# Second expert assignment moved into the first expert pass, with rows written to pages of their expert

**Trace summary.** The page is one execution under the profiler, slowest core; times in us unless marked ns, Lnnn a source line. Parts: engine busy times, 40 slices in busy tenths (PEclk is TensorE's granted clock), DMA queues, the critical chain, the costliest instruction groups (busy, mean ns, idle before and its releaser), DMA issues. The chain is left out here.

```text
span 1982.4 us, 37107 instructions
## 1 busy us (share of the span) xinstructions
PE 1468.8 (74%) x11346; PEld 1184.2 (60%) x11347; DVE 1168.6 (59%) x2780; ACT 663.5 (33%) x781; POOL 580.0 (29%) x640
## 2 busy tenths in 40 slices
PE   2669979322125445469999999990869999999997
PEld 0223357211114334468888888880448999999996
DVE  0124323466766656775767778766956666666663
ACT  0111112355930000004445656563024444444442
POOL 1000000000940000013445666654024444444442
PEclk8779989555555555559999999995979999999999
DMA  9745466688630011011112222321001111111100
GB/s 188 247 179 183 169 200 222 193 294 271 226 112 23 21 41 42 3 58 32 48 46 68 89 87 92 106 77 55 0 25 46 48 47 45 42 42 46 42 29 4
DMA packets 81434, 188.00 MB, mean 95 GB/s; under 512 B 11391, under 2 KB 46870, under 8 KB 79570
## 3 DMA queue, kind: packets, MB, share of 16 engines
q1 hardware_dynamic: 63842, 140.77, 21.6%
q0 software_dynamic: 17536, 46.48, 7.9%
HBM read 137.66 MB, written 53.74 MB: 97 GB/s over the span
## 5 line engine op out<-in xcount | busy, mean ns | idle before, releaser
L1318 PE MATMUL two_psh<-two_xT,up_high 128*128 128x256 f16 x1472 | 361.9, 275 | 0.9 <-DVE two_xT L1448 0.9
L1335 PE MATMUL two_psy<-down_high,two_hT 128*128 x1472 | 360.6, 273 | 0.8 <-DVE two_hT L1439 0.8
L1335 PE MATMUL one_psy<-down_high,one_hT 128*128 (+1 forms) x1280 | 317.5, 276 | 0.7 <-DVE one_hT L1439 0.7
L1318 PE MATMUL one_psh<-one_xT,up_high 128*128 128x256 f16 x1280 | 316.7, 276 | 0.8 <-DVE one_xT L1448 0.8
L1067 POOL TENSOR_TENSOR up_low<-scaled,up_high 128x1024 f16<-128x1024 f32 (+1 forms) x32 | 69.3, 2167 | 507.1 <-ACT up_high L1062 507.0
L623 PE MATMUL greedy_psx<-greedy_reached,greedy_best_open 128*88 128x77 bf16 (+1 forms) x672 | 67.6, 272 | 185.4 <-DVE greedy_reached L694 185.4
L1318 PE MATMUL two_psh<-two_xT,up_low 128*128 128x256 f16 x736 | 202.5, 275 | 0.0
L1335 PE MATMUL two_psy<-down_low,two_hT 128*128 x736 | 200.9, 273 | 0.0
L1335 PE MATMUL one_psy<-down_low,one_hT 128*128 (+1 forms) x640 | 176.9, 276 | 0.0
L1318 PE MATMUL one_psh<-one_xT,up_low 128*128 128x256 f16 x640 | 176.5, 276 | 0.0
L623 PEld LDWEIGHTS greedy_psx<-greedy_reached,greedy_best_open 128*88 128x88 bf16 x672 | 55.6, 186 | 193.0 <-DVE greedy_reached L694 193.0
(11 more groups left out here) (273 smaller groups left out, 2941.1 us busy)
## 6 DMA issues: line engine op xcount, KB each, us to landing
stage<-in_moe_w SPq DMA_DIRECT2D x64, 1024.0 KB, 5.1
zr<-z_scratch SPq DMA_DIRECT2D x20, 512.0 KB, 3.8
u_scratch<-ut SPq DMA_DIRECT2D x20, 512.0 KB, 2.8
z_scratch<-zt SPq DMA_DIRECT2D x21, 480.0 KB
uc<-u_scratch SPq DMA_DIRECT2D x21, 480.0 KB
xt<-in_x SPq DMA_DIRECT2D x21, 468.0 KB
y_scratch<-yt SPq DMA_DIRECT2D x21, 468.0 KB
stage<-in_moe_w_turned SPq DMA_DIRECT2D x8, 1024.0 KB, 5.2
```

The lines of the kernel that those rows point to most:

```text
L1318: last = nc.tensor.matmul(psh[:, j, :], weights.up[a][:, bass.ds(e, 1), k * F + j * P:k * F + (j + 1) * P].rearrange("p o f -> p (o f)"), ...
L1335: last = nc.tensor.matmul(psy[:, q, 0:W], hT[s][:, a, j, q * P:(q + 1) * P], weights.down[b][:, bass.ds(e, 1), j, 0:W], start=(j == 0 and ...
```

**Starting point.**

| what | value |
|---|---|
| median of 3 runs | 1988.46 us |
| the profiled execution | 1984.26 us, span 1982.4 us |
| TensorE matmul busy | 1468.8 us (74%) |
| VectorE busy | 1168.6 us (59%) |
| ScalarE busy | 663.5 us (33%) |
| GpSimd busy | 580.0 us (29%) |
| mean DMA rate | 95 GB/s |

**Computes.**

```python
def reference(**kw):
    X = np.fft.rfft(x, axis=1) * (filt_r + 1j * filt_i)[None]
    x = np.fft.irfft(X, n=2496, axis=1).reshape(9984, 256)

    # first mixture: 8 experts, each takes exactly N // 8 = 1248 rows
    logits = x @ w_gate                         # (9984, 8)
    for idx in np.argsort(-logits.flatten()):   # greedy, best score first
        tok, e = idx // 8, idx % 8
        if assigned[tok] >= 0 or counts[e] >= 1248:
            continue
        assigned[tok] = e; counts[e] += 1
    x = rows of expert e: np.maximum(x @ w1[e], 0) @ w2[e]      # 256 -> 1024 -> 256

    # second mixture: argmax of the cosine, no capacity
    xn = x / (norm(x) + 1e-6); en = expert_emb / (norm(expert_emb) + 1e-6)
    logits = xn @ en.T / tau
    expert = argmax(logits); p = exp(logits - max); gate = p[expert] / (sum(p) + 1e-9)
    return rows of expert e: gate * (np.maximum(x @ w1[e], 0) @ w2[e])
```

**Patch.** The second assignment is worked out inside pass one, for two pairs (four tiles) at a time. VectorE picks the expert of each row in `choose`, TensorE counts the rows of each expert before it in `rank`, and VectorE works out the row's place in `send`. A running count, capacity and shift for each expert hold the state; pages of 256 rows are given to an expert when its count passes its capacity. The rows go to the scratch with 10 further columns: 8 scaled scores, the number of the row plus one, and the number of the expert. The scratch has 46 pages and is filled with zeros during the greedy assignment. Pass two reads the pages in order with plain transfers, takes the expert from the row, and works out the gate factor there. The sums of squares go to ScalarE, and the two reductions for the largest magnitude become one. `choose_experts` and the second `slot_table` are gone, and 29 weight chunks are replaced within the pass, 3 at its end.

```diff
 greedy_owner, sync and gpsimd
+            sp.wait_ge(blank, 1)
+            sp.dma_start(pages.rearrange("(k p) w -> p k w", p=P),
+                         nothing[:, :].rearrange("p (o w) -> p o w", o=1).broadcast_to([P, T2, ROW])).then_inc(emptied, 16)
             weights.turned_loads(sp, ins["moe_w2_turned"])
+            sp.wait_ge(emptied, 16)
...
 experts_pass, order of the pairs, loads
-            for t in (-2, -1, 0, 1, 2, 3):
-                body(t // 2, t % 2, None)
+            for t in range(-2, 8):
+                body(t // 2, t % 2, t // 2 % 2, None)
...
-            for t in range(4 * quads + 4, NT + 3):
+            for t in range(4 * quads + 4, NT + 5):
...
+        else:
+            @block.sync
+            def _(sp):
+                def load(p, s):
...
+                    if later(p, s, 2):
+                        sp.wait_ge(x_split, t - 1)
+                        sp.wait_ge(powered, t - 1)
+                    sp.dma_start(xg[s][:, :, :], src[bass.ds(PAIR * t, PAIR), :].rearrange("(q p) w -> p q w", p=P)).then_inc(x_in[s], 16)
...
 gpsimd
+            def scatter_sorted(p, s, h):
...
+                pool.wait_ge(routed, p + 1)
                 if later(p, s, 2):
                     pool.wait_ge(y_out[s], 32 * p)
+                nc.gpsimd.tensor_copy(sidx[s][:, :], slots[:, bass.ds(C * p + Q * s, Q)]).then_inc(scopied, 1)
...
+                for q in range(Q):
+                    nc.gpsimd.indirect_dma_start(dst, bass.IndirectOffsetOnAxis(sidx[s][:, q:q + 1], 0), yr[h][:, Q * s + q, :], None,
+                                                 bounds_check=last_y, oob_is_err=False).then_inc(y_out[s], 16)
...
+                if sort:
+                    gather(p + 1, s)
                 if chunk:
                     weights.low(pool, 1, *chunk)
+                if not sort:
+                    scatter(p - 1, s)
+                elif s:
+                    scatter_sorted(p - 2, 0, h)
+                else:
+                    scatter_sorted(p - 3, 1, 1 - h)
             pipelined(pool, body)
+            if sort:
+                weights.split_low(pool, 1, REFILLED)
...
 tensor
+            def rank(p):
...
+                pe.wait_ge(owned, p + 1)
+                nc.tensor.matmul(psr[:, :, :], route.ones[:, :], upto[:, :, :], start=True, stop=False)
+                nc.tensor.matmul(psr[:, :, :], route.before[:, :], own[:, :, :], start=False, stop=True).then_inc(ranked, 1)
...
                             if f == 0:
                                 turn_x(*after(p, s))
-                                if s == 0:
-                                    fetch(p + 1)
+                                fetch(*after(p, s), h ^ s)
+                                if s == 0 and sort:
+                                    rank(p - 2)
...
 scalar
+                if not sort:
...
+                    nc.scalar.activation(logit[s][:, :, :], xg[s][:, :, D:D + E], ACT.Exp).then_inc(powered, 1)
+            def y_square(p, s, h):
...
+                for q in range(Q):
+                    c = Q * s + q
+                    nc.scalar.activation(sqj[:, :], yr[h][:, c, 0:D], ACT.Square, accum_out=squares[h][:, c:c + 1]).then_inc(squared, 1)
+                    act.wait_ge(squared, 4 * p + c + 1)
+                if s == 1:
...
+                    nc.scalar.activation(norm[h][:, :], squares[h][:, :], ACT.Sqrt).then_inc(rooted, 1)
...
                 x_high(p + 1, s)
+                if sort:
+                    y_square(p - 1, s, 1 - h)
             pipelined(act, body)
+            if sort:
+                weights.split_high(act, 1, REFILLED)
...
 vector: x_factor (the end of it and of x_low in pass two alone), y_copy
-                V.tensor_reduce(ends[s][:, 0, :], xg[s][:, :, :], AX.X, ALU.max)
-                V.tensor_reduce(ends[s][:, 1, :], xg[s][:, :, :], AX.X, ALU.min).then_inc(measured, 1)
-                dve.wait_ge(measured, 3 * t + 1)
-                V.scalar_tensor_tensor(most[s][:, :], ends[s][:, 1, :], -1.0, ends[s][:, 0, :], ALU.mult, ALU.max).then_inc(measured, 1)
+                V.tensor_reduce(ends[s][:, :], xg[s][:, :, 0:D], AX.X, ALU.max, apply_absolute_value=True).then_inc(measured, 1)
...
+                if not sort:
+                    V.tensor_copy(route.experts[0:1, bass.ds(t, 1)], xg[s][0:1, 0, LABEL:LABEL + 1].bitcast(I32)).then_inc(labelled, 1)
+                    dve.wait_ge(labelled, 3 * t + 1)
+                    V.tensor_scalar(missing[s][:, :], xg[s][:, :, TOKEN], 0.0, FAR, ALU.is_equal, ALU.mult).then_inc(labelled, 1)
+                    dve.wait_ge(labelled, 3 * t + 2)
+                    V.scalar_tensor_tensor(route.out_idx[:, bass.ds(Q * t, Q)], missing[s][:, :], -1.0, xg[s][:, :, TOKEN],
+                                           ALU.add, ALU.add).then_inc(labelled, 1)
...
+                if not sort:
+                    dve.wait_ge(powered, t + 1)
+                    V.tensor_reduce(total[s][:, :], logit[s][:, :, :], AX.X, ALU.add).then_inc(weighed, 1)
+                    dve.wait_ge(weighed, t + 1)
+                    V.tensor_scalar(total[s][:, :], total[s][:, :], 1e-9, None, ALU.add).then_inc(summed, 1)
+                    dve.wait_ge(summed, t + 1)
+                    V.reciprocal(route.weight[:, bass.ds(Q * t, Q)], total[s][:, :]).then_inc(inverted, 1)
...
+                    if sort and later(p, s, 4):
+                        dve.wait_ge(y_out[s], 32 * (p - 1))
...
-                if gate:
-                    dve.wait_ge(y_ready, Q * t + q + 1)
-                    V.scalar_tensor_tensor(sqj[:, :], yr[s][:, q, 0:D], 1.0, yr[s][:, q, 0:D], ALU.mult, ALU.mult,
-                                           accum_out=gate[1][:, bass.ds(Q * t + q, 1)]).then_inc(squared, 1)
...
 vector: the new steps, each waiting for the one before it
+            def choose(p, h):
...
+                dve.wait_ge(y_ready, 4 * p + 4)
+                step(V.tensor_scalar(logit[:, :, :], yr[h][:, :, D:D + E], route.rtau[:, :], None, ALU.mult))
+                step(V.tensor_reduce(top[:, :], logit[:, :, :], AX.X, ALU.max))
+                step(V.tensor_tensor(under[:, :, :], logit[:, :, :], by_column(top), ALU.subtract))
+                step(V.scalar_tensor_tensor(best[:, :, :], under[:, :, :], 0.0,
+                                            route.prio[:, :].rearrange("p (o e) -> p o e", o=1).broadcast_to([P, C, E]), ALU.is_equal, ALU.mult))
+                step(V.tensor_reduce(choice[:, :], best[:, :, :], AX.X, ALU.max))
+                step(V.tensor_tensor(choice[:, :], choice[:, :], route.filled[:, bass.ds(C * p, C)], ALU.mult))
+                step(V.tensor_tensor(own[:, :, 0:C], route.prio[:, :].rearrange("p (e o) -> p e o", o=1).broadcast_to([P, E, C]),
+                                     choice[:, :].rearrange("p (o c) -> p o c", o=1).broadcast_to([P, E, C]), ALU.is_equal))
+                V.tensor_tensor_scan(upto[:, :, :].rearrange("p e c -> p (e c)"), fresh[:, :, :].rearrange("p e c -> p (e c)"),
+                                     own[:, :, :].rearrange("p e c -> p (e c)"), 0.0, ALU.mult, ALU.add).then_inc(owned, 1)
+            def send(p, h):
...
+                dve.wait_ge(rooted, p + 1)
+                step(V.tensor_scalar(norm[h][:, :], norm[h][:, :], 1e-6, None, ALU.add))
+                step(V.reciprocal(inv[h][:, :], norm[h][:, :]))
+                step(V.tensor_tensor(yr[h][:, :, D:D + E], under[:, :, :], by_column(inv[h]), ALU.mult))
+                step(V.tensor_copy(yr[h][:, :, TOKEN], route.token[:, bass.ds(C * p, C)]))
+                step(V.tensor_scalar(yr[h][:, :, LABEL].bitcast(I32), choice[:, :], -1.0, float(E), ALU.mult, ALU.add))
+                dve.wait_ge(ranked, p + 1)
+                step(V.tensor_tensor(where[:, :, :], psr[:, :, 0:C], over_c(count), ALU.add))
+                step(V.tensor_tensor(count[:, :], count[:, :], psr[:, :, C], ALU.add))
+                step(V.tensor_scalar(need_i[:, :], count[:, :], float(PAIR - 1), None, ALU.add))
+                step(V.tensor_scalar(need_i[:, :], need_i[:, :], -PAIR, None, ALU.bitwise_and))
+                step(V.tensor_copy(need[:, :], need_i[:, :]))
+                step(V.tensor_tensor(added[:, :], need[:, :], capacity[:, :], ALU.subtract))
+                step(V.tensor_tensor_scan(used[:, :], added[:, :], nothing[:, :], used[:, E - 1:E], ALU.add, ALU.add))
+                step(V.tensor_tensor(move[:, :], used[:, :], need[:, :], ALU.subtract))
+                step(V.tensor_tensor(move[:, :], move[:, :], shift[:, :], ALU.subtract))
...
+                step(V.tensor_tensor(beyond[:, :, :], where[:, :, :], over_c(capacity), ALU.is_ge))
+                step(V.tensor_tensor(beyond[:, :, :], beyond[:, :, :], over_c(move), ALU.mult))
+                step(V.tensor_tensor(where[:, :, :], where[:, :, :], over_c(shift), ALU.add))
+                step(V.tensor_tensor(where[:, :, :], where[:, :, :], beyond[:, :, :], ALU.add))
```

(155 more changed lines are left out.)

198 lines of the change are left out of this document (70 added, 128 removed).

**Forecast.** The prediction took TensorE to set the pace inside both passes, with almost nothing to do between them. It summed 1988 - 79 (hole freed) + 22 (16 of stalls in pass one, 6 in pass two) = 1931 us, range 1903 to 1960 us.

**Outcome.** The edit cost 1.7% of the run time.

The kernel after took 2021.39 us, the median of 4 runs (2016.88 to 2024.88), against 1988.87 us (4 runs, 1982.88 to 1990.93): a ratio of 1.0169, 95% interval 1.0152 to 1.0187. It is slower by 32.5 us. The profiled execution took 2024.88 us, with a span of 2023.0 us.

What follows compares the result with a forecast made beforehand.

Steps and rivals of the forecast that it cites:

- What the removal frees: Between the passes: without the table work, TensorE's hole of about 119 us shrinks to 40 us, freeing 79 us.
- TensorE sets the pace inside the passes: Both passes: TensorE bounds them, busy 379.31 of 380 us in pass one and 497.53 of 512 in pass two.
- The stall in pass one: Pass one: `send`, 19 steps or 4 us on every other pair, stalls TensorE 0.8 us each of 20 times, 16 us.
- The mean over pairs: Pass one: VectorE's work goes from 8.3 us to near 9.4 us a pair, below TensorE.
- The way to the other side: Pass one: steps stretch beside GpSimd, VectorE limits at 13 us a pair, about 1995 us in all; chance of slower 0.05.
- Pass two: Pass two: its own added steps cost 6 us.
- The stage before pass one: Before pass one: no cost charged; the fill with zeros runs hidden beside the greedy assignment.

**Why the prediction was wrong.**

The forecast was 1931 us, 57 us less than before; the kernel after took 32.5 us more. The main cause of the slowdown: in pass one, on every other pair, VectorE runs `send`, a chain of 24 small steps, in one block just ahead of the low part of the hidden layer, and TensorE runs dry behind it. Pass one went from 443.5 to 540.7 us. With the sorting steps left out it took 448.1 us; with the same steps in the same pair, but in four places, 484.3 us; with GpSimd's weight subtraction narrowed to a sixteenth, 511.5 us; with both edits 455.7 us, and 1921.4 us for the whole, beside 1991.32 us for the kernel before.

- **What the removal frees.** Forecast: 79 us, a hole of 119 us that becomes 40. Measured, cut a little otherwise, between the last matmul of the up projection in pass one and the first in pass two: 126.6 us became 54.4, so 72.2 us. The mechanism was right and the size near. What stays is the last two `send` blocks, the last weight chunks (GpSimd ends them at 1489 us) and the first load, which is issued behind them at 1493.7 us.
- **TensorE sets the pace inside the passes.** This was read from its busy share, 379 of 380 us, and it holds only as long as every other engine delivers on time. In the kernel after it does not hold in pass one.
- **The stall in pass one, the step that failed.** The forecast saw that `send` stands whole ahead of work that TensorE waits for, and charged 0.8 us for each of 20 blocks, 16 us, with no reason for the 0.8. Pass one lost 97.2 us, about 4.9 us a block: 67 us of idle time and 30 us of longer busy time. Three things were mis-sized. The block has 24 steps and not 19, 5.1 to 5.3 us and not 4, where nothing disturbs it; TensorE then waited 2.1 to 2.8 us each time. While the weights are replaced, one step of a block lies beside GpSimd's subtraction and takes about 2 us, and the block 7.0 to 7.4 us; TensorE waited 4.1 to 5.0 us behind each of 11 such blocks. And after a stall of 4.9 us the granted clock was near 0.50 for about 6 us, which was in no term of the sum; over pass one it fell from 0.99 to 0.93, some 26 us. In all 17 blocks that it waited behind, the wait was 2.1 to 3.0 us shorter than the block; by that, as an estimate, even a block of 4 us would have cost 1 to 2 us each time.
- **The mean over pairs.** The forecast gave VectorE 9.4 us of work a pair, below TensorE's 11.1, and took this for slack. The sum was about right: VectorE was busy for 362.77 us of pass one, 9.1 us a pair. But the block falls whole on one pair of two, and the hidden layer of that pair can't wait: in one such pair the high part was ready at 1117.3 us and VectorE came to the low part at 1123.4. With the block in four places VectorE was busy just as long (364 us) and pass one was 56.4 us faster, so the place of the steps is the larger cause, not their sum.
- **The way to the other side.** The strongest rival in the forecast named steps stretched beside GpSimd, VectorE as the limit and a pace of 13 us a pair, 1995 us in all. The pace came (540.7 us for 40 pairs is 13.5), but not because VectorE became the limit: it was busy for 67% of pass one. Narrowing the subtraction gave back 29.2 us, and the stretching hit one step in each of 11 blocks, not the whole chain; that the pace agrees is luck.
- **Pass two.** Forecast 6 us more for its own steps; it took 2.4 us less, 521.4 us.
- **The stage before pass one.** Forecast: nothing; measured 18.0 us more. The first instruction of the gate preparation, which runs behind the untouched filter, already came 7.7 us later (362.9 to 370.6); in four further kernels with the same code up to there it came at 364.1 to 370.8, so this varies between executions. Some 8 us more lie in the scan of the weights, whose 32 squares began over 110.0 us before and 117.8 us after, and over 115 to 117 us in those four; they wait for their loads (58.0 and 67.4 us). The fill with zeros is not the cause of that: it was issued at 573.5 us, after the scan, and took 52.2 us. Why the scan's loads took longer was not tried and stays open; with one trace of the kernel before, a difference between executions is not excluded.

The Trainium skill, page "GPSIMD Engine Reference", section "Key points", says that GpSimd shares its SBUF interfaces with VectorE, with contention for VectorE instructions in a 2-port mode or with two SBUF inputs. The trace agrees: the step of 1.94 us has two inputs in SBUF and ended 0.03 us after GpSimd's subtraction, and the same step took 0.16 us in the first half of pass one.

The page "VectorE: DVE Perf Modes" of the Trainium skill, section "Rules for kernel authors", says of chained operations to minimise their count rather than the semaphores. The trace shows what the count costs: undisturbed, nearly all steps took 0.16 to 0.24 us each, with 4 to 40 elements in a partition, and the 24 of `send` 5.3 us, a semaphore wait behind each among it. What the semaphores themselves cost no run here shows.

**What to carry to other kernels.**

When work is moved into a software-pipelined loop, size it by the longest block that stands ahead of the next piece of work the bounding engine waits for, not by the mean busy share of the engine that takes it on; then cut the block into parts for the places where that engine already waits. Add to a long stall what the granted clock costs afterwards, and look for what another engine runs at the same time: here one step stretched beside GpSimd took a stall of 2.1 to 2.8 us to between 4.1 and 5.0 us, and the lower clock came on top.

**What the runs showed of the hardware that was not expected.**

- A VectorE step with 4 elements in each partition took 1.94 us instead of 0.16 us, while it lay beside one GpSimd subtraction of 1024 columns (2.11 us). With the block in four places another step, with 32 elements, met a subtraction and took 2.00 us; with the subtraction narrowed to a sixteenth the mean of the first was 0.16 us again.
- A single idle stretch of 4.9 us on TensorE was followed by about 6 us at a granted clock near 0.50. Over pass one TensorE's busy time rose by 30 us (440.15 to 470.17); about 26 us of that are the lower clock, a quarter of what pass one lost (the same matmuls took 444.27 us at a granted clock of 1.00).
